# A second buffer for masked scores, and a new order of the first jobs' and the carried state's work, in linear attention fused with two feed-forward layers

## The edit

Masked scores go to `scores` for even jobs and to `part` for odd ones (a tile that the second layer uses later), so that masking job d waits for the attend product of job d - 2 and no longer for that of d - 1; GpSimd zeroes `part` in one more memset, and the second layer's first write to it waits for the last attend product. The scan's small products (`chain_decays`) are a function of their own, for jobs 0 and 1 behind both jobs' reciprocals. In the slots `carry_state` stands ahead of the weights' low parts, scans, reciprocals and scaling of later jobs, and `make_low(0)` stands ahead of `scale(2)`. ScalarE issues two of job 0's five moves, beside three of job 1's, and does so ahead of casting weights 3. Of TensorE's warm-up products three between jobs 0 and 1 go, two become one, and nine become ten.

```diff
--- before.py
+++ after.py
@@ -60,9 +60,9 @@
     DVE_ORDER = [m for slot in DVE_LOWS for m in DVE_LOWS[slot]]
     assert sorted(list(POOL_LOWS) + DVE_ORDER) == list(range(STEPS))
     assert sorted(CAST_AT.values()) == list(range(CASTS_BEFORE, STEPS))
-    IDENT_MADE, MASKS_MADE = 2, 8
+    IDENT_MADE, MASKS_MADE = 2, 9
     MOVES = 5
-    MOVED_BY_ACT = 3
+    MOVED_BY_ACT = (2, 3)
 
 
     BLOCKS = []
@@ -283,6 +283,10 @@
                 return o_ps[0], o_ps[1], o_ps[2]
             return s_ps[0], s_ps[1], a_ps
 
+        def scores_of(d):
+
+            return scores if d % 2 == 0 else part
+
         def last_unit(d):
             return place(d)[1] == PER_BATCH - 1
 
@@ -366,7 +370,7 @@
                 sp.wait_ge(y_copied, d + 1)
 
                 wait(sp, x_split, SPLITS_BEFORE[blk])
-                for to, src in moves(d)[MOVED_BY_ACT if d == FIRST_JOBS - 1 else 0:]:
+                for to, src in moves(d)[MOVED_BY_ACT[d] if d < FIRST_JOBS else 0:]:
                     sp.dma_start(to, src).then_inc(x_moved[d % 2], 16)
 
             def store(blk):
@@ -479,6 +483,7 @@
                                     base=HALF - 1, pattern=[[0, HALF]], channel_multiplier=-1).then_inc(masks_ready, 1)
             nc.gpsimd.memset(scores[:], 0.0).then_inc(masks_ready, 1)
             nc.gpsimd.memset(state_in[:], 0.0).then_inc(masks_ready, 1)
+            nc.gpsimd.memset(part[:], 0.0).then_inc(masks_ready, 1)
 
             pool.wait_ge(scanned, 1)
             load(0)
@@ -528,6 +533,9 @@
                 if layer_of(j) == 0:
                     nc.scalar.activation(g[:, s, 0:n], h_ps[s][:, 0:n], ACT.Prelu, alpha=SLOPE).then_inc(g_ready, 1)
                 else:
+                    if j == STEPS * ONES:
+
+                        act.wait_ge(y_ready, JOBS)
                     nc.scalar.activation(part[:, s, 0:n], h_ps[s][:, 0:n], ACT.Exp).then_inc(part_ready, 1)
 
             def make_high(j):
@@ -567,12 +575,12 @@
             cast_weights(1, 0)
             copy_turned(1)
             cast_weights(2, 0)
+            for d in range(FIRST_JOBS):
+                copy_y(d)
+                act.wait_ge(y_copied, d + 1)
+                for to, src in moves(d)[:MOVED_BY_ACT[d]]:
+                    nc.scalar.dma_start(to, src).then_inc(x_moved[d], 16)
             cast_weights(3, 0)
-            copy_y(0)
-            copy_y(1)
-            act.wait_ge(y_copied, FIRST_JOBS)
-            for to, src in moves(FIRST_JOBS - 1)[:MOVED_BY_ACT]:
-                nc.scalar.dma_start(to, src).then_inc(x_moved[1], 16)
             for m in range(4, CASTS_BEFORE):
                 cast_weights(m, 0)
             for j in range(LAG):
@@ -604,12 +612,14 @@
             steps_done = 0
 
             def scan_decay(d):
-                F, s, u0 = by_chunk(running[:, d % 2, :]), place(d)[1], pairs_of(d)
                 dve.wait_ge(decay_loaded[d % NB], load_count(d, 1))
 
                 wait(dve, prepared, prepared_after(d - 2))
                 nc.vector.tensor_tensor_scan(running[:, d % 2, :], decay_of(d), restart[:], 0.0, ALU.mult,
                                              ALU.add).then_inc(scanned, 1)
+
+            def chain_decays(d):
+                F, s, u0 = by_chunk(running[:, d % 2, :]), place(d)[1], pairs_of(d)
                 dve.wait_ge(scanned, d + 1)
                 before = chunk_decay[:].rearrange("p (u c) -> p u c", u=2)
                 now = (d // 2) % 2
@@ -627,6 +637,7 @@
 
             def invert(d, u):
                 part_of = slice(u * (SCAN // 2), (u + 1) * (SCAN // 2))
+                dve.wait_ge(scanned, d + 1)
                 nc.vector.reciprocal(decay_of(d)[:, part_of], running[:, d % 2, part_of]).then_inc(inverted, 1)
 
             def join_heads(d):
@@ -660,10 +671,10 @@
             def mask_scores(d):
                 dve.wait_ge(scores_ready, d + 1)
 
-                wait(dve, y_ready, d)
+                wait(dve, y_ready, d - 1)
                 allowed = causal[:].unsqueeze(1).to_broadcast([P, GROUPS, P])
                 for head in range(2):
-                    nc.vector.copy_predicated(scores[:, head, :].rearrange("p (g t) -> p g t", g=GROUPS), allowed,
+                    nc.vector.copy_predicated(scores_of(d)[:, head, :].rearrange("p (g t) -> p g t", g=GROUPS), allowed,
                                               banks(d)[head][:, 0:QK].rearrange("p (g t) -> p g t", g=GROUPS)
                                               ).then_inc(scores_masked, 1)
 
@@ -751,27 +762,32 @@
                 scan_decay(d)
                 invert(d, 0)
                 invert(d, 1)
+            for d in range(FIRST_JOBS):
+                chain_decays(d)
                 join_heads(d)
             dve.wait_ge(masks_ready, MASKS_MADE)
-            mask_scores(0)
-            carry_state(0)
-            mask_scores(1)
-            carry_state(1)
+            for d in range(FIRST_JOBS):
+                mask_scores(d)
+                carry_state(d)
             scan_decay(2)
+            chain_decays(2)
             invert(2, 0)
             for k in range(KT):
                 split_x(0, 0, k)
             invert(2, 1)
             join_heads(2)
+            make_low(0)
             scale(2)
-            make_low(0)
             for slot in range(SLOTS):
                 if slot + 1 < SLOTS:
                     make_low(slot + 1)
+                if slot - 1 in SLOT_JOB:
+                    carry_state(SLOT_JOB[slot - 1])
                 for m in DVE_LOWS.get(slot, ()):
                     make_w_low(m)
                 if slot + 4 in SLOT_JOB and SLOT_JOB[slot + 4] > 2:
                     scan_decay(SLOT_JOB[slot + 4])
+                    chain_decays(SLOT_JOB[slot + 4])
                 if slot + 3 in SLOT_JOB and SLOT_JOB[slot + 3] > 2:
                     invert(SLOT_JOB[slot + 3], 0)
                 if slot + 2 in SLOT_JOB and SLOT_JOB[slot + 2] > 2:
@@ -781,8 +797,6 @@
                     scale(SLOT_JOB[slot + 1])
                 if slot in SLOT_JOB:
                     mask_scores(SLOT_JOB[slot])
-                if slot - 1 in SLOT_JOB:
-                    carry_state(SLOT_JOB[slot - 1])
                 for blk, i, k in SPLIT_AT.get(slot, ()):
                     split_x(blk, i, k)
                 j = slot + LAG
@@ -854,7 +868,7 @@
                         end = ROW_B if i % UNIT < first_chunk and head == 0 else head * ROW_B + DH
                         at = (2 * i + head) * DH
                         last = mm(a[head * ROW_B:end, cols], v_t[:, d % NB, at:at + end - head * ROW_B],
-                                  scores[:, head, cols], start=False, stop=True, skip_group_check=True)
+                                  scores_of(d)[:, head, cols], start=False, stop=True, skip_group_check=True)
                 last.then_inc(y_ready, 1)
 
             def first_product(j):
@@ -904,13 +918,12 @@
             pe.wait_ge(masks_ready, IDENT_MADE)
             score(0)
             update_states(0)
-            warm_up(3)
             score(1)
             attend(0)
             update_states(1)
-            warm_up(2)
+            warm_up(1)
             attend(1)
-            warm_up(9)
+            warm_up(10)
             for j in range(LAG):
                 first_product(j)
             for slot in range(SLOTS):
```

## The program it belongs to

```python
# q, k, v, alpha: (4, 8, 768, 48); x: 3072 tokens of 384; w_in 384 x 2048, w_out 2048 x 384, two layers
for t in range(S):
    state = alpha[:, :, t, :, None] * state + np.einsum('bhd,bhe->bhde', k[:, :, t], v[:, :, t])
    y[:, :, t] = np.einsum('bhd,bhde->bhe', q[:, :, t], state)
x = y.transpose(0, 2, 1, 3).reshape(B * S, H * D)
h = x @ w_in                                   # first layer
x = np.maximum(0.01 * h, h) @ w_out
h = x @ w_in2                                  # second layer
return np.where(h > 0.0, h, np.exp(np.minimum(h, 0.0)) - 1.0) @ w_out2
```

## Where the time went without the edit

| what | value |
|---|---|
| median of three runs | 926.78 us (923.44 to 929.84) |
| the profiled execution, its own time | 919.04 us |
| its span in the profile | 917.3 us |
| TensorE busy | 903.9 us (99%) |
| VectorE busy | 501.4 us (55%) |
| ScalarE busy | 293.1 us (32%) |
| GpSimd busy | 63.0 us (7%) |

### One profiled run, no edit

How to read it: one execution, slowest core, us unless ns; L and a number is a source line. 1 busy time by engine, 2 the same in 40 slices (tenths; PEclk the granted TensorE clock), 3 DMA queues, 4 the chain that set the end, 5 groups by cost and what they waited for, 6 DMA issues and landing times.

```text
span 917.3 us, 12958 instructions
## 1 busy us (share of the span) xinstructions
PE 903.9 (99%) x4966; PEld 760.1 (83%) x4966; DVE 501.4 (55%) x885; ACT 293.1 (32%) x534; POOL 63.0 (7%) x64
## 2 busy tenths in 40 slices
PE   8988999999999999999999999999999999999998
PEld 6888988888888888888888888888888888888886
DVE  7788666646655663775222364445445454454443
ACT  2352232223223222322244433322332323322322
POOL 7130000000000000000025420000000000000000
PEclk9999999999999999999999999999999999999999
DMA  8654321130231223110022320100200200200101
GB/s 225 193 160 140 87 75 48 49 95 35 55 89 48 66 65 94 37 49 18 9 74 99 104 69 1 39 32 0 69 1 1 69 0 1 70 1 1 34 1 35
DMA packets 50701, 53.62 MB, mean 58 GB/s; under 512 B 8784, under 2 KB 44368, under 8 KB 50640
## 3 DMA queue, kind: packets, MB, share of 16 engines
q1 hardware_dynamic: 47760, 39.79, 15.8%
q0 software_dynamic: 2304, 12.58, 4.0%
q10 hardware_dynamic: 576, 0.43, 0.2%
HBM read 38.62 MB, written 9.44 MB: 52 GB/s over the span
## 4 chain that ended last, share of the span: by engine, by line
PE 94%; DVE 4%; issue 1%; ACT 0%; DMA 0%; ACTq 0%; DVEq 0%
PE h_ps L875 14%; PE h_ps L877 14%; PE h_ps L876 14%; PE o_ps L890 14%; PE o_ps L892 14%; PE o_ps L891 14%; PE a_ps L856 3%; PE s_ps L816 2%; PE a_ps L847 2%; PE a_ps L833 1%; PE h_ps L900 1%; PE a_ps L823 1%; DVE q_k_decay L630 1%; DVE scores L666 1%; DVE running L611 1%
## 5 line engine op out<-in xcount | busy, mean ns | idle before, releaser
L739 DVE TENSOR_TENSOR g_lo<-g,g_hi 128x512 fp32r<-128x512 f32 (+1 forms) x208 | 135.3, 651 | 251.7 <-ACT g_hi L538 106.6
L875 PE MATMUL h_ps<-x_hi,w_hi 128*128 128x512 f32 (+1 forms) x624 | 238.0, 381 | 0.6 <-DVE x_lo L719 0.3
L890 PE MATMUL o_ps<-g_hi,w_hi 128*128 128x512 f32 (+1 forms) x624 | 232.6, 373 | 0.7 <-DVE g_lo L739 0.7
L877 PE MATMUL h_ps<-x_hi,w_lo 128*128 128x512 f32 (+1 forms) x624 | 232.8, 373 | 0.0
L892 PE MATMUL o_ps<-g_hi,w_lo 128*128 128x512 f32 (+1 forms) x624 | 232.7, 373 | 0.0
L876 PE MATMUL h_ps<-x_lo,w_hi 128*128 128x512 f32 (+1 forms) x624 | 232.7, 373 | 0.0
L891 PE MATMUL o_ps<-g_lo,w_hi 128*128 128x512 f32 (+1 forms) x624 | 232.6, 373 | 0.0
L529 ACT ACTIVATE g<-h_ps 128x512 f32<-128x512 f32 (+1 forms) x112 | 60.1, 537 | 248.8 <-PE h_ps L877 247.8
L875 PEld LDWEIGHTS h_ps<-x_hi,w_hi 128*128 128x128 f32 x624 | 117.4, 188 | 22.5 <-issue 1.9
L890 PEld LDWEIGHTS o_ps<-g_hi,w_hi 128*128 128x128 f32 x624 | 117.5, 188 | 21.6 <-issue 0.9
L877 PEld LDWEIGHTS h_ps<-x_hi,w_lo 128*128 128x128 f32 x624 | 117.3, 188 | 20.9
(11 more groups left out here) (74 smaller groups left out, 482.4 us busy)
## 6 DMA issues: line engine op xcount, KB each, us to landing
w_raw<-w_layers POOLq DMA_DIRECT2D x16, 768.0 KB, 4.9
q_k_decay<-qkd SPq DMA_DIRECT2D x32, 224.0 KB, 4.1
x_raw<-x_mid SPq DMA_DIRECT2D x6, 768.0 KB, 5.9
x_mid<-y_out SPq DMA_DIRECT2D x5, 768.0 KB, 3.8
q_k_decay<-qkd SPq DMA_DIRECT2D x16, 227.5 KB, 3.3
q_k_decay<-qkd SPq DMA_DIRECT2D x32, 112.0 KB, 2.7
x_raw<-y_pair SPq DMA_DIRECT2D x71, 48.0 KB, 2.0
v_t<-v_pairs SPq DMA_DIRECT2D x16, 192.0 KB, 4.3
```

The costliest lines, as they stand in the source:

```text
L739: nc.vector.tensor_tensor(g_lo[:, j % G_SLOTS, 0:n], g[:, s, 0:n], g_hi[:, j % G_SLOTS, 0:n].bitcast(F32), ALU.subtract).then_inc(g_lo_rea ...
L875: mm(ps, w_hi[:, m, cols], x_hi[:, blk % 2, k, 0:n], start=(k == 0), stop=False)
L877: last = mm(ps, w_lo[:, m, cols], x_hi[:, blk % 2, k, 0:n], start=False, stop=(k == KT - 1))
L890: mm(ps, w_hi[:, m, cols], g_hi[:, s, 0:n], start=(m == 0), stop=False)
```

## On the chip

Run time stayed within half a per cent, down by 0.42%.

| kernel | median us | lowest to highest | runs |
|---|---|---|---|
| before | 924.3 | 921.12 to 929.84 | 11 |
| after | 920.08 | 919.33 to 921.1 | 11 |

The ratio after/before is 0.9958, 95% interval 0.9941 to 0.9975: 4.2 us, 0.5% faster. How large the gain is depends on the runs of before that it is taken against: four sets of them have medians of 924.3, 923.19, 926.57 and 922.86 us. But the two traced executions stand the other way round: 917.3 us of span before, 918.7 after.

The account below looks back on a forecast made before the run. It took TensorE as the bound, busy for 903.9 of 917.3 us. Start 2.2 plus carry 3.5 less reciprocals 0.3 gave 5.4 us; 926.8 - 5.4 = 921.4 us, range 917.0 to 926.0.

Parts of the forecast that it names:

- the carry's place: In later jobs' slots, the carry goes first on VectorE, taking about 3.5 of attend's 4.4 us waits on the state.
- nothing pays behind the first 100 us: TensorE is never idle between about 100 and 900 us, so nothing in those 800 us can pay.
- The base of three runs: The time of before, 926.8 us, from which the gain was taken; its three times spread over 6.4 us.
- The start: In the first 100 us, the serial start up to the first second product: together about 2.2 us gained.
- the 0.3 us that this frees: At the start, small products no longer ahead of two jobs' reciprocals: operands of score 1 ready near 13.95, not 14.28.
- The second buffer: At the start, masking job 1 runs under attend 0, at about 15.2 to 16.5; attend 1 ends 1.6 us earlier.
- The 0.7 us wait of the first second product: At the start, this wait goes, with slot 0's low part ahead of job 2's scaling (1.35 us).
- Taking out warm-ups: At the start, three warm-ups (1.31 us) leave; score 1 then starts when its operands are ready, near 13.95, not 15.19.
- The late cast: Weight cast 3 near 23 us, refill load 1.7 us later, may hold ScalarE at cast 6; part of 929 us rival.
- The later reciprocals: In later jobs, VectorE's reciprocals come later but scoring is hardly delayed: 0.3 us taken off; part of 929 us rival.

## Review

### Why the prediction was right, and which steps of it were not

The time was forecast as 921.4 us, a gain of 5.4 on 926.8, and came as 920.08, a gain of 4.2 on the 924.3 us that more runs of before gave. The direction and one mechanism, the carry's place, were right, and so was it that nothing pays behind the first 100 us (TensorE is idle for 0.7 us between 100 and 150 and not at all from there to 900). That the time came so near is in good part luck: three errors of 4 to 7 us offset each other. The base of three runs was 2.5 us above the median of 11 and 3.9 above the 922.9 us beside which the parts were measured; the carry was worth 7.5 us and not 3.5; and the rest of the change cost 4.7 us where 2.2 were to be won.

**The main cause of the gain is the carried state's new place in the slots.** Moved alone in the kernel before, it took the time from 922.9 to 915.4 us; put back alone in the kernel after, it cost 8.1 us. It pays twice. It removes TensorE's waits on the state: 4.4 us in the trace before, 1.2 after (0.5 with the carry alone ahead). That was forecast (3.5 us), and 3.2 came. And it removes what such a wait does to TensorE's clock, which was not forecast. With the carry back in its old place the clock was 0.78 and 0.66 in stretches of 5 us behind two waits of 2.6 and 2.1 us. In 44 runs of the kernel before the time follows the clock, from 919.8 us at 0.999 and more to 927.3 us at 0.992 to 0.994; with the carry alone ahead all four runs had 0.999 or more and lay between 914.9 and 916.0 us. The Trainium skill, TensorE: Matmul & The Clock Gate, What's actually happening, gives the two levels as 1.2 and 2.4 GHz, the lower one after idle time. With the carry put back the trace agrees: behind the two waits an attend's matmul takes 421 ns, and 272 ns where the clock is high.

**The start was forecast 2.2 us earlier and came 5.5 us later** (the first second product at 36.57 us for 31.11; 4.6 later than the 31.97 us of a second trace of before). The step that failed is the one that put the small products of the scan behind the reciprocals and counted only the 0.3 us that this frees. There they meet GpSimd's first weight low parts: the product of 112x2 elements of job 1 took 3.81 us for 0.16, and masking, the carry and the attend of job 0 stood behind it. With the products back behind each scan, and nothing else changed, masking job 0 started at 13.57 us instead of 17.90 and the kernel took 916.75 us, 3.3 less. The Trainium skill, SBUF — State Buffer, Who interferes with whom, states that a VectorE instruction with two inputs in SBUF contends with a GpSimd instruction that reads SBUF, and calls the port pair that they share an exclusive lock. The traces agree: the operations that stretched have two SBUF inputs (the small product 3.81 us, a scan 2.33 for 1.24, the low part of x 2.04 for 0.43), while masking job 1 and the carry's step out of PSUM, with one, ran at 1.34 and 0.34 us beside the GpSimd low part of 18.87 to 20.70 us in the trace after. The cast of x, with a single input, took 1.08 to 1.25 us for 0.29 beside a low part as well; the same section of the Trainium skill counts casts among the operations that can take the shared ports in a faster mode. Which mode the cast was in, no trace here shows.

**The second buffer** was to bring 1.6 us, by masking job 1 before the attend of job 0 is done. With the products and the warm-ups as of old and the buffer kept, job 1 was masked from 16.57 us instead of 18.42, but the copy behind its attend started only 0.2 to 0.5 us earlier (22.06 us against 22.28 to 22.57 in three traces with the old start). The buffer was not tried alone. The 0.7 us wait of the first second product did go, as forecast.

**Taking out warm-ups was forecast to be free**, three of them counting for their 1.31 us alone. What it cost is not shown. In the trace after, the clock fell while TensorE waited 4.10 us for the state, to 0.86 and 0.80 in the two stretches of 10 us from 10 us on, and the attend of job 0 took 1.97 us for 1.09; nine warm-ups put into that wait brought 2.0 us (918.06), so the fall behind the stall is worth about that. In the traces with those nine and with the products put back, the clock fell at about 13 us, ahead of the place of the three that had been taken out. And with the products first, the old warm-ups brought nothing (916.84 against 916.75): in the trace with them the clock stayed up until 29 us, and the start was held by the split of x, which GpSimd's low part 3 stretched by 1.6 us. That low part came later since ScalarE's weight cast 3 had been put behind the moves.

**The late cast** was named, but for a stall of ScalarE on its next load. That stall is there (3.3 us ahead of cast 6) and cost TensorE no wait. What the late cast does in the traces is to move a GpSimd low part onto VectorE's splits; this is read from the traces and was not tested by putting the cast back. With the products put back, with or without the old warm-ups, the first second product starts 1.5 us later than with the carry alone ahead (33.4 and 33.5 us against 32.0), which is what the rest of the start still costs.

**The later reciprocals** were charged 0.3 us. TensorE's waits for scaled q and k stayed at 0.8 us, so they cost nothing.

The traced run of before had none of the falls of the clock, so no row of it could show what they cost; the spread of its timed runs (6.4 us, all above the traced 919.0) could have.

### What to carry to other kernels

Before small work is moved on VectorE, look at what GpSimd runs at the new place: here an operation of 0.16 us took 3.81, as long as two subtractions of GpSimd, and it held all that followed it. Where TensorE is the bound, a wait of 2 us can cost more than itself, since the clock can drop for what comes behind it (here 3.9 us of waits removed brought 7.5 us); so put first on a helper engine whatever TensorE waits for next. When a traced run lies under all the timed ones, compare their clocks before reading the difference of two traces as the effect of a change: here the traces said +1.4 us and the timed runs -4.2.

### What the runs showed of the hardware

- A VectorE product with two small inputs did not get in between two GpSimd subtractions that ran back to back: it started at 13.89 us, beside a GpSimd scaling product that ended at 14.16, and ended at 17.70, with the second subtraction.
- TensorE's clock fell behind idle times of 1.97 to 2.6 us in some traces and did not behind 2.1 us in the traced run of before. In two traces it fell between 13.1 and 13.5 us, where TensorE had been idle for no more than 0.5 to 0.8 us and then 0.6 us, behind 8 us of unbroken work. The same program had clocks from 0.992 to 1.000 over the span from run to run.
